# Attention rows of 64x32 matmuls on eight places of TensorE's array, in place of 64x64 on four

### What is the reference?

```python
def _attn_ref(r, k, v, w, u):            # B, H, S, D = 4, 8, 768, 48
    for t in range(S):
        cur = np.einsum('bhd,bhe->bhde', u[None] * kt, vt)
        y[:, :, t] = np.einsum('bhd,bhde->bhe', rt, state + cur)
        state = wt[:, :, :, None] * state + np.einsum('bhd,bhe->bhde', kt, vt)

def _moe_ref(x, w_in, w_out):            # 3072 x 384, 384 x 2048, 2048 x 384
    h = x @ w_in
    g = np.where(h >= 1, h, np.where(h <= -1, 0.0, (h + 1) ** 2 / 4))
    return g @ w_out

def _moe2_ref(x, w_in, w_out):
    h = x @ w_in
    g = np.where(h > 0.0, h, np.exp(np.minimum(h, 0.0)) - 1.0)
    return g @ w_out
```

### What was edited?

The rows' matmuls have stationary operands of 32 columns (a quarter of the chunk) in place of 64, and so twice the number; their outputs go to all four quarters of the partitions. Each place of the array that ends its part of a row adds one to `y_filled`: six for a row of the first chunk, eight for a later one, where it was three. In a pair of heads the order is also changed. VectorE and the queue wait for the sum that `rows_filled` gives.

```diff
--- before.py
+++ after.py
@@ -38,6 +38,7 @@
 CH = 128
 NC = S // CH
 HALF = CH // 2
+QUARTER = CH // 4
 PAD = 64
 HP = H // 2
 GP = 2 * HP
@@ -380,6 +381,10 @@
             F = [i for i in range(2 * FT) if level_at(i) == (k, g, l)][0]
             return 2 + sum(len(rows_begun(i)) for i in range(F))
 
+        def rows_filled(k, b):
+
+            return 6 * B + 8 * ((k - 1) * B + b + 1) if k else 6 * (b + 1)
+
         def stages(k, g):
 
             return STAGES_FIRST if k < 2 else STAGES_MIXED if (k, g) == (2, 0) else STAGES
@@ -464,7 +469,7 @@
                 if (k, g) == (2, 0):
                     sp.wait_ge(kt_filled, B + 2)
                     sp.dma_start(k_[g], kT[k, g]).then_inc(rk_in[g], 16)
-                    sp.wait_ge(y_filled, 3 * (B + 2))
+                    sp.wait_ge(y_filled, rows_filled(1, 1))
                     sp.dma_start(r_[g], rT[k, g]).then_inc(rk_in[g], 16)
                     inputs = inputs[2:]
                 sp.wait_ge(state_ready, k * B - 2 + 2 * g)
@@ -841,35 +846,35 @@
                     before = last_level_at(k, b)
                     pe.wait_ge(masked[before[1]], masked_after(before[0], before[1], ("level", before[2])))
 
-                def from_state(i, a, h):
+                def from_state(i, a, q):
                     ps, j = slice(a * PAD, a * PAD + D), (b % 2) * HP + i
-                    whole = a == 1 and h == 0
-                    out = (y if a == 0 else y_low)[h * HALF:(h + 1) * HALF, i * E2 + (0 if whole else a * D):i * E2 + (a + 1) * D]
-                    mm(out, r_[g][ps, j * CH + h * HALF:j * CH + (h + 1) * HALF],
-                       state_area[ps, b * HP + i, 0 if whole else D:E2],
-                       start=i == 0, stop=i == HP - 1 and whole, skip_group_check=True)
-
-                def from_steps(i, a, s, h):
+                    steps = slice(q * QUARTER, (q + 1) * QUARTER)
+                    whole = a == 1 and q < 2
+                    out = (y if a == 0 else y_low)[steps, i * E2 + (0 if whole else a * D):i * E2 + (a + 1) * D]
+                    last = mm(out, r_[g][ps, j * CH:(j + 1) * CH][:, steps], state_area[ps, b * HP + i, 0 if whole else D:E2],
+                              start=i == 0, stop=i == HP - 1 and whole, skip_group_check=True)
+                    if i == HP - 1 and whole:
+                        last.then_inc(y_filled, 1)
+
+                def from_steps(i, a, s, q):
                     j = (b % 2) * HP + i
                     hs, n = slice(s * HALF, (s + 1) * HALF), a * GP + j
-                    scores = (near if s == h else cross)[g][hs, n * HALF:(n + 1) * HALF]
-                    last = mm((y if s == 0 else y_low)[h * HALF:(h + 1) * HALF, i * E2 + a * D:i * E2 + (a + 1) * D],
-                              scores, v_[g][hs, j * E2 + a * D:j * E2 + (a + 1) * D], start=k == 0 and i == a == 0,
-                              stop=i == HP - 1 and a == 1, skip_group_check=True)
+                    scores = (near if s == q // 2 else cross)[g][hs, n * HALF:(n + 1) * HALF]
+                    last = mm((y if s == 0 else y_low)[q * QUARTER:(q + 1) * QUARTER, i * E2 + a * D:i * E2 + (a + 1) * D],
+                              scores[:, q % 2 * QUARTER:(q % 2 + 1) * QUARTER], v_[g][hs, j * E2 + a * D:j * E2 + (a + 1) * D],
+                              start=k == 0 and i == a == 0, stop=i == HP - 1 and a == 1, skip_group_check=True)
                     if i == HP - 1 and a == 1:
                         last.then_inc(y_filled, 1)
 
                 for i in range(HP + 1):
                     if k > 0 and i < HP:
-                        from_state(i, 0, 0)
-                        from_state(i, 1, 1)
-                        from_state(i, 0, 1)
-                        from_state(i, 1, 0)
+                        for a in range(2):
+                            for q in range(4):
+                                from_state(i, a, q)
                     if i:
                         for a in range(2):
-                            from_steps(i - 1, a, 0, 0)
-                            from_steps(i - 1, a, 1, 1)
-                            from_steps(i - 1, a, 0, 1)
+                            for s, q in ((0, 0), (0, 1), (1, 2), (1, 3), (0, 2), (0, 3)):
+                                from_steps(i - 1, a, s, q)
 
             def state_step(k, b):
 
@@ -1399,7 +1404,7 @@
             def output(k, b):
 
                 dve.wait_ge(vd_ready[b // 2], k + 1)
-                dve.wait_ge(y_filled, 3 * (k * B + b + 1))
+                dve.wait_ge(y_filled, rows_filled(k, b))
                 nc.vector.tensor_tensor(ynat[:, b, :], ynat[:, b, :], banks(k, b)[1][:, 0:DM], ALU.add).then_inc(y_added, 1)
                 ps = slice(HALF if k == 0 else 0, P)
                 dve.wait_ge(y_added, k * B + b + 1)
```

### Where does the old version spend its time?

The page is one execution under the profiler, slowest core; times in us unless marked ns, Lnnn a source line. Parts: engine busy times, 40 slices in busy tenths (PEclk is TensorE's granted clock), DMA queues, the critical chain, the costliest instruction groups (busy, mean ns, idle before and its releaser), DMA issues.

```text
span 984.7 us, 22361 instructions
## 1 busy us (share of the span) xinstructions
PE 974.6 (99%) x9722; PEld 799.1 (81%) x9722; DVE 589.2 (60%) x919; ACT 502.6 (51%) x896; POOL 48.7 (5%) x44
## 2 busy tenths in 40 slices
PE   8999999999999999999999999999999999999998
PEld 6899997888788888888888888888888888888886
DVE  6888878898888788877444545334334334333332
ACT  3665555454554535453556766445445544544444
POOL 6930000000000000000000000000000000000000
PEclk9999999999999999999999999999999999999999
DMA  8732312202220221112050100000100000000000
GB/s 313 247 118 88 116 71 93 83 17 81 98 82 2 103 80 78 69 47 98 1 193 33 33 33 0 33 33 1 33 33 33 32 1 33 33 1 0 33 1 33
DMA packets 24833, 61.67 MB, mean 63 GB/s; under 512 B 2464, under 2 KB 7200, under 8 KB 24736
## 3 DMA queue, kind: packets, MB, share of 16 engines
q1 hardware_dynamic: 24736, 60.25, 17.3%
HBM read 50.80 MB, written 9.44 MB: 61 GB/s over the span
## 4 chain that ended last, share of the span: by engine, by line
PE 95%; DVE 3%; DMA 1%; issue 1%; ACT 0%; SPq 0%; ACTq 0%; DVEq 0%
PE down_banks L707 42%; PE work_banks L707 29%; PE first_up_bank L707 22%; DVE att L1278 2%; PE work_banks L822 1%; PE work_banks L902 1%; DMA att<-wT_dram 1%; DVE work_banks L1290 0%; DVE att L1260 0%; DVE g_lo L1444 0%; DVE scratch L1468 0%; DVE att L1290 0%; DVE ynat L1406 0%; DVE ynat L1403 0%; DVE att L1339 0%
## 5 line engine op out<-in xcount | busy, mean ns | idle before, releaser
L707 PE MATMUL down_banks<-g_hi,wout_lo 128*128 128x512 f32 (+1 forms) x624 | 244.2, 391 | 0.1
L707 PE MATMUL down_banks<-g_lo,wout_hi 128*128 128x512 f32 (+1 forms) x624 | 235.3, 377 | 0.0
L707 PE MATMUL down_banks<-g_hi,wout_hi 128*128 128x512 f32 (+1 forms) x624 | 235.3, 377 | 0.0
L1444 DVE TENSOR_TENSOR g_lo<-scratch,g_hi 128x512 fp32r<-128x512 f32 (+1 forms) x192 | 128.2, 668 | 109.2 <-ACT g_hi L1027 109.0
L1027 ACT CAST g_hi<-scratch 128x512 fp32r<-128x512 f32 (+1 forms) x192 | 116.0, 604 | 95.9 <-PE down_banks L707 71.4
L1127 ACT ACTIVATE scratch<-first_up_bank,consts 128x512 f32<-128x512 f32 (+1 forms) x88 | 57.2, 650 | 193.3 <-PE first_up_bank L707 109.9
L707 PEld LDWEIGHTS down_banks<-g_hi,wout_lo 128*128 128x128 f32 x624 | 117.3, 188 | 26.6 <-DVE g_lo L1444 0.9
L707 PEld LDWEIGHTS down_banks<-g_hi,wout_hi 128*128 128x128 f32 x624 | 117.3, 188 | 23.4
L707 PEld LDWEIGHTS down_banks<-g_lo,wout_hi 128*128 128x128 f32 x624 | 117.5, 188 | 21.2
L1543 DVE SCALAR_TENSOR_TENSOR scratch<-scratch,work_banks 128x512 f32<-128x512 f32 x72 | 49.6, 688 | 133.4 <-ACT scratch L1199 133.4
L707 PE MATMUL first_up_bank<-x_hi,win_lo 128*128 128x512 f32 (+1 forms) x336 | 128.0, 381 | 0.6 <-ACT second_q L1134 0.3
(11 more groups left out here) (128 smaller groups left out, 1141.3 us busy)
## 6 DMA issues: line engine op xcount, KB each, us to landing
att<-rT_dram SPq DMA_DIRECT2D x12, 512.0 KB, 4.3
att<-kT_dram SPq DMA_DIRECT2D x12, 512.0 KB, 3.5
att<-wT_dram SPq DMA_DIRECT2D x12, 512.0 KB, 5.3
r_nat<-rN_dram SPq DMA_DIRECT2D x12, 384.0 KB, 4.5
k_nat<-kN_dram SPq DMA_DIRECT2D x12, 384.0 KB, 4.4
att<-vN_dram SPq DMA_DIRECT2D x12, 384.0 KB, 5.7
x_dram<-r_nat SPq DMA_DIRECT2D x18, 256.0 KB, 2.3
ynat<-x_dram SPq DMA_DIRECT2D x6, 768.0 KB, 4.2
```

The source lines that it names most:

```text
L707: return nc.tensor.matmul(out, lhsT, rhs, start=start, stop=stop, **kw)
L1444: nc.vector.tensor_tensor(g_of(g_lo, F), sum_of(F), g_of(g_hi, F).bitcast(F32), ALU.subtract).then_inc(glo_ready, 1)
```

### What were the times without the change?

| what | value |
| --- | --- |
| measured time, median of 3 runs | 988.15 us (987.49 to 988.53) |
| span of the profiled execution | 984.7 us |
| TensorE (PE) matmuls | 974.6 us busy, 99% |
| TensorE weight loads (PEld) | 799.1 us busy, 81% |
| VectorE (DVE) | 589.2 us, 60% |
| ScalarE (ACT) | 502.6 us, 51% |
| GpSimd (POOL) | 48.7 us, 5% |
| chain of waits that ended last | PE 95%, DVE 3%, DMA 1%, issue 1% |
| granted TensorE clock | 0.9 or more of full speed in all 40 slices |

### What was predicted before the run?

TensorE was taken to bound the kernel, with a single array place limiting each row. Savings of 20 x 0.30 = 6 us and 4 x 0.15 = 0.6 us, all on the path, gave 981.5 us, range 976 to 993.

### What happened to the run time?

The edit cost 3.2% of the run time.

The changed kernel takes 1018.48 us (median of 5 runs, 1015.8 to 1020.18), the kernel before 987.49 us on the same chips (also 5 runs). The ratio is 1.032, with a 95% interval of 1.030 to 1.034: 31 us slower, where 6.6 us faster had been forecast.

A forecast was written before the change was run, and what follows sets the result against it.

The forecast's parts named there:

- TensorE sets the end: Whole kernel: TensorE is 95% of the chain of waits and busy 99% of the span, so all savings are on the path.
- one place of the array as the limit of a row: Twenty later rows: busiest place, 24 records at 48 ns, 1.15 us instead of 1.54; 0.30 us taken per row, 6 us less.
- The four rows of the first chunk: First chunk's rows, 24 matmuls each: expected 0.15 us shorter each, 4 x 0.15 = 0.6 us less.
- its rival: Rows' small matmuls: if 10.6 ns a record is the floor, doubling records costs 20 x 0.16 = 3 us; slower 0.25.
- the 6 us version of the rival: Rows' small matmuls: loading within one half as floor, with the steps' heavier half, costs up to 6 us; slower 0.25.
- finer signals cost nothing: Rows' signals to VectorE: the more precise signals should be hidden; no cost in us was given.

### Why was the prediction wrong?

The main cause is instruction supply. By quarters, a row is an unbroken run of 160 small matmul records, 192 with the state step behind it, and TensorE's instructions come in transfers of 16 KB, some 127 records each. Where the end of such a block falls late inside a row, TensorE has used up its instructions before the next block is there and stands still for 1.5 to 4.2 us. With 64 small matmuls more in the preamble, and the rows untouched, all seven stops left the rows in which they stood and others came up elsewhere; with large matmuls put between the pieces of every row, they shrank from 13.4 us to 2.5 us behind the preamble.

How the 29.3 us between the two profiled spans come together:

- Stops: TensorE's idle time without a visible cause went from 0.9 to 17.6 us, 16.7 us.
- Clock: at three of the stops a stretch began in which the granted clock was 0.50 (1.2 GHz), 12.5 us of matmuls in all instead of 3.4 us. A stretch at half speed does half its work, so up to 9.1/2 = 4.5 us.
- Rows: an undisturbed row takes 1.86 us instead of 1.54, and there are 20, 6.4 us.
- Stopped rows: beside the idle time, seven later rows with a stop took 0.05 to 0.28 us more than undisturbed ones, 1.3 us.
- These make 28.9 us, and the remaining 0.4 us were not traced. So the stops with what hangs on them are up to 22.5 us of the 29.3, the rows' own length 6.4 us.

Point by point:

- That TensorE sets the end, so that every gain or loss in its small matmuls shows in full, held.
- The forecast took one place of the array as the limit of a row, from starts that stood evenly 58 ns apart at one place, and gave a record of 32 columns on eight places a shorter time, 1.24 us a row (1.54 - 0.30). This step failed. With half of the steps' matmuls cut to 8 loaded and 8 streamed columns, a row still took 1.86 us; the places had room, and records could not be issued faster. What limits a 64x64 record does not limit a 64x32 one: at 64 columns a record costs 19.2 ns and stays at 18.5 ns with half the stream, at 32 columns the limit is the pace of issue, 11.6 ns over a row.
- The four rows of the first chunk, which have only the steps' part and were forecast 0.15 us shorter each, hardly changed: the last of them takes 1.02 us with 96 records, 10.6 ns each, instead of 1.07 us with 48.
- For the rows' own length the forecast had the right reason as its rival: 10.6 ns a record as a floor of issue. It priced it at 3 us from a level of the scores with 64 records, where measured rows of 160 gave 6.4 us. The doubling of the count, 80 to 160, wins only if a record costs less than half, 9.6 ns; the level's own 10.6 ns already said that it does not. The loss in the half of the array with more work, the 6 us version of the rival, was not its cause: with the records spread evenly over both halves a row took 1.93 us.
- No term stood for the supply of instructions. The profile before had the facts for it: the queue of instructions with its 77 packets and 1.26 MB, 16 KB each, and its longest run of small records in a later row, 80 and 32 behind it, 112 in all, less than the 127 that one block holds; the changed rows have 160 and 192. The Trainium skill, "Runtime: NRT & Kernel Launch", on instruction fetch mechanics, says that instructions are refilled in 16 KiB blocks, 256 instructions, which agrees with the 16 KB transfers here. It also calls the cost of crossing a block "mostly hidden". For the kernel before that holds, with 0.9 us of such idle time; after the change the trace shows the opposite, 17.6 us.
- That finer signals cost nothing held: eight signals a row instead of three, on the old matmuls, gave a ratio of 0.9998 (0.998 to 1.001).

Left open: why a block's transfer begins when it does (in the preamble's stop of 4.2 us it began 2.1 us after TensorE's last start, and in the one at 370 us 1.1 us after), why some stops bring the half clock and others as long do not, and what decides which rows stop: with the program shifted by 64 matmuls one of seven rows expected to stop did not, and stops came up also 43 records inside a run and among large matmuls behind a row. Nor do the runs tell whether the 11.6 ns of a record in a long run are the issue itself or already the pace at which instructions arrive: 127 such records last 1.5 us, and a transfer takes 0.9 to 1.5 us.

### What carries over to other kernels?

Splitting small matmuls to use more places of the array pays only if a record's cost more than halves; the distance between starts of the split size, over a run as long as the real one, tells, and at 11 ns a record this one was already at the floor of issue. Count the instructions of the longest unbroken run of small ones against what one transfer of the instruction queue brings, and keep the run below it or put large matmuls in between where they are due anyway. That is no safe bound, since short runs with few large matmuls between them stopped too (1.9 us, 43 records inside one), so look for idle time put to "issue" in the profile after. Three of the seven long stops also cost the clock. Do not alternate two sizes of stationary operand in one run.

### What did the hardware show that had not been expected?

- TensorE used up 16 KB of instructions, about 127 records of 11.6 ns, in 1.5 us. A transfer took 0.9 to 1.5 us and the matmuls went on 1.2 to 1.5 us after it landed.
- Where the stops fall changes the time: behind the preamble the shifted program took 6.7 us more than the changed one (977.6 against 970.9 us), with 19.7 us of idle time put to issue there instead of 13.4 us.
- With 64 matmuls in the preamble that load 128 columns and stream 8, the granted clock fell to 0.50 without any stop: TensorE had been busy since 1.5 us without a gap, and the clock stood there from 9.6 us, in the midst of them, to 30.1 us. They stood 112 ns apart before it and 213 ns after.
- A stop of 1.04 us was enough, in one kernel, for 10.2 us at a granted clock of 0.50; four of 1.5 to 2.2 us in the changed kernel had none behind them.
- A change between 64 and 32 columns of the stationary operand inside a run cost 0.1 to 0.2 us: a row took 2.38 to 2.45 us with the sizes mixed, against 1.54 and 1.86 us with one size.
- Records that load 8 columns and stream 8, in place of 32 and 48, cost the same in a long run, 1.86 us for the row either way.
